# The first MLP's last token chunk: inner layer as block products by Strassen's scheme

**Trace summary.** One profiled execution on the slowest core, in us unless ns is written; L12 is line 12 of the kernel. 1 busy time (PEld: TensorE's weight loads), 2 busy tenths in 40 slices (PEclk: granted clock), 3 DMA queues, 4 the chain that ended last, 5 costly groups with the idle time before them and its releaser, 6 DMA issues.

```text
span 827.6 us, 12894 instructions
## 1 busy us (share of the span) xinstructions
PE 798.1 (96%) x4466; PEld 680.8 (82%) x4466; DVE 539.4 (65%) x1016; ACT 441.8 (53%) x962; POOL 440.9 (53%) x455
## 2 busy tenths in 40 slices
PE   5878899999999999999999999999999999999997
PEld 3667688888888888878888889999999888888886
DVE  6899685786965857777675342154439777767663
ACT  5898676675755645656545234325135444444431
POOL 6899377757754645456454313164534555555510
PEclk8898999999999999999999999999999999999999
DMA  5622258667675455364443458333300000000001
GB/s 160 177 81 70 100 173 282 200 217 237 199 252 191 131 185 174 118 198 145 165 143 128 153 171 312 128 127 127 126 5 0 26 26 27 27 13 26 26 21 43
DMA packets 68431, 105.71 MB, mean 128 GB/s; under 512 B 29072, under 2 KB 40336, under 8 KB 68240
## 3 DMA queue, kind: packets, MB, share of 16 engines
q1 hardware_dynamic: 68064, 104.85, 38.7%
q10 hardware_dynamic: 304, 0.05, 0.0%
HBM read 83.38 MB, written 21.50 MB: 127 GB/s over the span
## 4 chain that ended last, share of the span: by engine, by line
PE 86%; DVE 9%; issue 2%; ACT 1%; SPq 1%; DMA 1%; POOL 0%; POOLq 0%; DVEq 0%
PE banks L1578 23%; PE banks L1590 23%; PE banks L1733 10%; PE banks L1660 10%; PE banks L1554 6%; PE banks L1527 5%; PE banks L1478 4%; DVE pt_lo L1214 2%; PE banks L1720 2%; PE banks L1484 1%; DVE neg_max L1196 1%; PE banks L1544 1%; DVE k_lo L1158 1%; DMA q_raw<-in_q_t 1%; DVE phi L1163 1%
## 5 line engine op out<-in xcount | busy, mean ns | idle before, releaser
L1590 PE MATMUL banks<-g_hi,wr 128*128 128x512 f32 (+1 forms) x640 | 196.1, 375 | 0.5 <-POOL g_lo L758 0.4
L1590 PEld LDWEIGHTS banks<-g_hi,wr 128*128 128x128 f32 x640 | 118.4, 188 | 15.5 <-POOL g_lo L758 0.8
L1578 PE MATMUL banks<-xc_hi,wr 128*128 128x512 f32 x384 | 130.6, 401 | 0.0
L740 POOL TENSOR_SCALAR prob<-prob,inv_sum,gate_all 128x576 f32<-128x576 f32 (+2 forms) x144 | 106.2, 748 | 42.6 <-DVE inv_sum L1207 42.5
L758 POOL TENSOR_TENSOR g_lo<-gu,g_hi 128x512 fp32r<-128x512 f32 x48 | 63.7, 1326 | 116.8 <-ACT g_hi L937 116.7
L1590 PE MATMUL banks<-g_lo,wr 128*128 128x512 f32 (+1 forms) x320 | 117.5, 367 | 0.0
L895 ACT ACTIVATE pt_hi<-banks 128x512 fp32r<-128x512 f32 x144 | 71.7, 519 | 49.3 <-PE banks L1527 47.7
L1214 DVE TENSOR_TENSOR pt_lo<-banks,pt_hi 128x512 fp32r<-128x512 f32 x144 | 81.6, 586 | 6.7 <-ACT pt_hi L895 5.6
L888 ACT ACTIVATE prob<-banks,neg_max 128x576 f32<-128x576 f32 (+2 forms) x144 | 78.1, 549 | 13.2 <-DVE neg_max L1196 9.5
L1578 PEld LDWEIGHTS banks<-xc_hi,wr 128*128 128x128 f32 x384 | 72.2, 188 | 14.3
L1578 PE MATMUL banks<-xc_lo,wr 128*128 128x512 f32 x192 | 74.8, 390 | 0.0
(11 more groups left out here) (146 smaller groups left out, 1885.2 us busy)
## 6 DMA issues: line engine op xcount, KB each, us to landing
wr<-split_w SPq DMA_DIRECT2D x96, 512.0 KB, 3.4
split_w<-wr SPq DMA_DIRECT2D x32, 512.0 KB, 4.5
k_raw<-in_k_t SPq DMA_DIRECT2D x16, 288.0 KB, 3.3
out<-o SPq DMA_DIRECT2D x18, 256.0 KB, 2.0
q_raw<-in_q_t SPq DMA_DIRECT2D x16, 256.0 KB, 2.8
vm_raw<-in_v_main SPq DMA_DIRECT2D x16, 256.0 KB, 3.3
wr_raw<-in_w_in SPq DMA_DIRECT2D x16, 256.0 KB, 4.1
wr_raw<-in_w_out SPq DMA_DIRECT2D x16, 256.0 KB, 4.2
```

The costliest lines, as they stand in the source:

```text
L740: pool.tensor_scalar(pr, pr, inv_sum[i % 2][:, columns(t, h)], gate, ALU.mult, ALU.mult).then_inc(prob_done, 1)
L1578: mm = pe.matmul(out_bank, w[:, a, k], x[:, k], start=(i == 0), stop=(i == 3 * KC - 1))
L1590: mm = pe.matmul(out_bank, w[:, a, k], g, start=(i == 0), stop=(i == 11))
```

**Starting point.**

- time, median of 3 runs: 829.86 us
- profiled execution, time: 829.34 us
- its span: 827.6 us
- granted PE clock, mean share: 0.989
- PE busy in the span: 798.1 us (96%)
- DVE / ACT / POOL busy in the span: 539.4 / 441.8 / 440.9 us
- chain that ended last: PE / DVE: 86% / 9%
- DVE busy from 620 to 640 us: 18.88 of 20 us
- PE waits from 470 to 650 us, on other engines: 0.4 us

**Task.**

```python
def _moe_ref(x, w_in, w_out):            # x: 2304 x 512, w_in: 512 x 2048, w_out: 2048 x 512
    h = x @ w_in
    g = h * (1.0 / (1.0 + np.exp(-h)))
    return g @ w_out

def _moe2_ref(x, w_in, w_out, g_ln):     # w_in: 512 x 1024, w_out: 1024 x 512
    h = x @ w_in
    e = np.exp(h - h.max(-1, keepdims=True))
    solu = h * (e / (e.sum(-1, keepdims=True) + 1e-09))
    mu, var = solu.mean(-1, keepdims=True), solu.var(-1, keepdims=True)
    return ((solu - mu) / np.sqrt(var + 1e-06) * g_ln) @ w_out

x = attention(q, k, v, M_prev, z_prev, beta)   # 4 x 8 heads of 576 x 64, laid out as 2304 x 512
return _moe2_ref(_moe_ref(x, ...), ...)
```

**Patch.** The inner layer of the last chunk takes two feature blocks, two halves of the inner dimension and the two token halves at once: 8 pairs of 7 products, each of 6 matmuls of 384 columns. The token sums are made once (DVE), the weight sums for each pair (POOL), and both are split on chip (ACT the high, DVE or POOL the low parts); raw weights are loaded for it in eight sets. Three products of each pair are copied out of PSUM by ACT, and DVE adds them to others. The order of the stage is now LAST: pairs ("P") and output groups of eight tiles ("B", n). The second MLP's weight splits move behind the last pair, and six of the last group's eight tiles stand before pair 0 of the second MLP, two behind it. Cut to its core:

```diff
-EARLY = 29
+NPAIR3 = NF1 // 2
+LAST = [("P", 0), ("P", 1), ("P", 2), ("B", 0), ("P", 3), ("P", 4), ("B", 1), ("P", 5), ("P", 6), ("B", 2), ("P", 7), ("B", 3)]
+PRODUCTS3 = [(S2, T2, 2), (A11, B11, 0), (S1, T1, 1), (S3, T3, 2), (A12, B21, 0), (S4, B22, 1), (A22, T4, 2)]
+L6, L1, L5, L7, L2, L3, L4 = range(7)
+SETS3 = ((0, 1, 2), (3, 4, 5))
+WSET = (0, 1, 2, 1, 0, 1, 0, 1)
+OPEN3 = 5
+BEFORE_PAIR0 = 6
...
 # SP
+            def load_set(p, after):
+                if after is not None:
+                    sp.wait_ge(l_done, 7 * (after + 1))
+                s = WSET[p]
+                raw = w3_raw[s][:, 0:4].rearrange("p a k n -> p (a k n)")
+                sp.dma_start(raw, w1_in[:, 2 * p:2 * p + 2].rearrange("p j k n -> p (j k n)")).then_inc(w3_in[s], 16)
...
 # POOL
+            def sum_w3(p):
+                s = WSET[p]
+                a11, a12, a21, a22, s1, s2, s3, s4 = [w3_raw[s][:, n] for n in range(8)]
+                pool.wait_ge(w3_in[s], set_loads(p))
+                pool.tensor_tensor(s1, a21, a22, ALU.add).then_inc(w3_sum, 1)
+                pool.tensor_tensor(s3, a11, a21, ALU.subtract).then_inc(w3_sum, 1)
+                pool.wait_ge(w3_sum, 4 * p + 1)
+                pool.tensor_tensor(s2, s1, a11, ALU.subtract).then_inc(w3_sum, 1)
+                pool.wait_ge(w3_sum, 4 * p + 3)
+                pool.tensor_tensor(s4, a12, s2, ALU.subtract).then_inc(w3_sum, 1)
...
 # ACT
+            def w3_high(p):
+                s = WSET[p]
+                act.wait_ge(w3_in[s], set_loads(p))
+                act.activation(w3_hi[s][:, A11:A12 + 1], w3_raw[s][:, 0:2], ACT.Copy).then_inc(w3_hi_done, 1)
+                act.wait_ge(w3_sum, 4 * p + 4)
+                act.activation(w3_hi[s][:, A22:S4 + 1], w3_raw[s][:, 3:8], ACT.Copy).then_inc(w3_hi_done, 1)
+            def keep3(p, product):
+                act.wait_ge(l_done, 7 * p + product + 1)
+                if p:
+                    act.wait_ge(l_added, 3 * p - (product == L6))
+                act.activation(kept3[:, product], bank[SETS3[p % 2][PRODUCTS3[product][2]]][:, 0:CHL], ACT.Copy).then_inc(l_kept, 1)
...
 # DVE
+                if s == CHUNK_STARTS[NC] - 3:
+                    xs_add()                      # four sums of token blocks, 768 elements each
+                if s == CHUNK_STARTS[NC] - 2:
+                    for b in (T2, T1, T3, T4):
+                        xs_low(b)                 # their low parts
+                    w3_low(0)                     # low weights of pair 0: 512 and 1,280 elements
+            w3_low(1)
...
+                if kind == "P":
+                    if n == 1:
+                        w3_low(2)
+                    sum3(n, L5)
+                    add3(n, 1)
+                    sum3(n, L6)
+                    silu(h3_index(n, 0))
+                    add3(n, 2)
+                    silu(h3_index(n, 1))
+                    add3(n, 3)
+                    silu(h3_index(n, 2))
+                    late = n
...
+                else:
+                    for i in range(4):
+                        w2i_low(i)
+                    for i in range(BEFORE_PAIR0):
+                        add_y3(6 * KC + i)
+                        if i < 3:
+                            w2i_low(4 + i)
+                    pair_front(0)
+                    moments(0, 0)
+                    middle(1, 1)
+                    for i in range(BEFORE_PAIR0, 2 * KC):
+                        add_y3(6 * KC + i)
                     scale_ln(0, 0)
                     moments(1, 1)
                     scale_ln(1, 1)
...
 # PE
+            def last_product(p, m):
+                a, b, at = PRODUCTS3[m]
+                out = SETS3[p % 2][at]
+                if m == L6:
+                    pe.wait_ge(w3_split, 2 * p + 2)
...
+                elif m == L4:
+                    pe.wait_ge(l_added, 3 * p + 1)
+                elif m in (L7, L2, L3):
+                    pe.wait_ge(l_kept, 3 * p + {L7: 1, L2: 2, L3: 3}[m])
...
+                for k in range(HK):
+                    for w, x in ((hi, xs_hi[b]), (hi, xs_lo[b]), (lo, xs_hi[b])):
+                        mm = pe.matmul(bank[out][:, 0:CHL], w[:, k], x[:, k], ...)
...
-            for i in range(NM):
-                for half in range(2):
-                    mlp3(i, half)
-                if i == EARLY - 1:
+            for kind, n in LAST:
+                at = 2 * KC * n
+                if kind == "P":
+                    for m in range(7):
+                        last_product(n, m)
+                elif n < 3:
+                    for i in range(2 * KC):
+                        last_back(at + i, range(4))
+                else:
+                    for i in range(OPEN3):
+                        last_back(at + i, range(2))
+                    for i in range(OPEN3):
+                        last_back(at + i, range(2, 4))
+                    for i in range(OPEN3, BEFORE_PAIR0):
+                        last_back(at + i, range(4))
                     pe.wait_ge(w2i_split, T4)
                     pe.wait_ge(gu_done, HALL)
+                    y3_free(at + OPEN3 - 1)
                     for m in range(7):
                         pair_product(0, m)
+                    for i in range(BEFORE_PAIR0, 2 * KC):
+                        last_back(at + i, range(4))
```

More of the change, by code:

```diff
@@ L155 @@
 M1, M6, M5, M2, M7, M3, M4 = range(7)
+NPAIR3 = NF1 // 2
[4 more added lines that the diff above has]
+WSET = (0, 1, 2, 1, 0, 1, 0, 1)
+Y3 = [(g, m, half) for g in range(3) for m in range(KC) for half in (1, 0)] + [
+    (3, 0, 1), (3, 1, 1), (3, 2, 1), (3, 0, 0), (3, 1, 0), (3, 2, 0), (3, 3, 1), (3, 3, 0)]
+Y3_AT = {u: n for n, u in enumerate(Y3)}
+Y3_BANKS = (6, 7, 3, 4) * 6 + (6, 7, 0, 1, 2, 3, 6, 7)
+OPEN3 = 5
+BEFORE_PAIR0 = 6
+TILE3 = {(0, 0): 0, (1, 1): 1, (0, 1): 2, (1, 0): 3}
+TILES3 = [(0, 0), (1, 1), (0, 1), (1, 0)]
+RING3 = 4
+W2_ORDER = [T2, B11, T1, T3, B21, B22, T4]
 CHUNK_STARTS = [WOVEN_FROM + STEPS * BATCH * c + after for c, after in enumerate((11, 10, 10, 10))]
@@ L384, in attention_moe_moe2_kernel @@
[L384 to L388, removed]
+        XW = 4 * CHL
+        xs_at = at
+        xs, at = place("xs", [P, NB, XW], F32R, xs_at)
+        xs_raw, _ = place("xs_raw", [P, NB, XW], F32, xs_at)
+        xs_hi = [xs[:, b, 0:XW // 2].rearrange("p (k n) -> p k n", k=HK) for b in range(NB)]
@@ new lines, in attention_moe_moe2_kernel, with place_set @@
+        xs_lo = [xs[:, b, XW // 2:XW].rearrange("p (k n) -> p k n", k=HK) for b in range(NB)]
+        xs_sum = [xs_raw[:, b, XW // 2:XW].rearrange("p (k n) -> p k n", k=HK) for b in range(NB)]
+        g3_at = at
+        g3_hi, at = place("g3_hi", [P, 12, CHL], F32R, at)
+        g3_lo, at = place("g3_lo", [P, 12, CHL], F32R, at)
+        g3_end = at
+        def place_set(n, at):
+            lo, _ = place(f"w3_lo{n}", [P, 8, HK, P], F32R, at)
+            raw, at = place(f"w3_raw{n}", [P, 8, HK, P], F32, at)
+            hi, at = place(f"w3_hi{n}", [P, 7, HK, P], F32R, at)
+            return raw, hi, lo, at
@@ new lines, in attention_moe_moe2_kernel @@
+        w3_raw, w3_hi, w3_lo = [], [], []
+        w3_at = x_at, at, g_at
+        for n in range(3):
+            raw, hi, lo, end = place_set(n, w3_at[n])
+            w3_raw.append(raw); w3_hi.append(hi); w3_lo.append(lo)
+            assert end <= (g_at, at + 4 * NF2 * DM, th_at)[n]
+        w2_out_raw, _ = place("w2_out_raw", [P, NF2, DM], F32, x_at)
+        w2_out_lo, end = place("w2_out_lo", [P, NF2, DM], F32R, x_at)
+        assert end <= g_at
+        w2_out_hi, at = place("w2_out_hi", [P, NF2, DM], F32R, w3_at[1])
@@ new lines, in attention_moe_moe2_kernel @@
+        w2_in_raw, w2_in_lo = [], []
+        end = g_at
+        for b in range(NB):
+            if b < 5:
+                raw, _ = place(f"w2_in_raw{b}", [P, HK, 512], F32, end)
+                lo, end = place(f"w2_in_lo{b}", [P, HK, 512], F32R, end)
+            else:
+                raw, _ = place(f"w2_in_raw{b}", [P, HK, 512], F32, at)
+                lo, at = place(f"w2_in_lo{b}", [P, HK, 512], F32R, at)
+            w2_in_raw.append(raw); w2_in_lo.append(lo)
+        assert end <= th_at
@@ L391, in attention_moe_moe2_kernel @@
         bn, at = place("bn", [P, 2, 2, 6], F32, at)
[L392 to L400, removed]
+        w2_in_hi = [xs[:, b, 0:HK * 512].rearrange("p (k n) -> p k n", k=HK) for b in range(NB)]
+        y_hi = xs[:, :, HK * 512:HK * 640].rearrange("p a (k n) -> p a k n", k=HK)
+        y_lo = xs[:, :, HK * 640:HK * 768].rearrange("p a (k n) -> p a k n", k=HK)
+        y_raw = xs_raw[:, :, HK * 640:HK * 768].rearrange("p a (k n) -> p a k n", k=HK)
         u2, _ = place("u2", [P, 2, FF2], F32, th_at)
@@ L436, in h_bank, with h3_source @@
             return unit_bank(NM * (n // NF1) + H_AT[n % NF1])
+        def h3_source(p, q):
+            a, b, c = SETS3[p % 2]
+            return (bank[a][:, 0:CHL], kept3[:, 4], bank[b][:, 0:CHL], bank[c][:, 0:CHL])[q]
         def y_bank(c, g, m):
```

(214 more changed lines are left out.)

193 lines of the change are left out of this document (121 added, 72 removed).

**Predicted.** The prediction took TensorE to run without a gap where the change acts, with added costs where it waits for VectorE, ScalarE and GpSimd. 829.9 - 8.3 + 3 + 1.5 + 5.3 = 831.4, predicted 831 us, range 824 to 837.

**Effect.** The edit cost 3.6% of the run time.

The kernel with the change takes 859.08 us (median) where the kernel before took 829.53 beside it: the ratio is 1.0363, with a 95% interval of 1.0344 to 1.0382. The medians differ by 29.5 us. One of the four executions of the kernel before took 2000.07 us; it is in that median and not in the ratio.

A forecast was written before the change was run, and what follows sets the result against it.

The forecast's parts named there:

- The products: Last chunk's inner layer on TensorE: 384 products of 384 columns fall to 336, 0.173 us each, so 8.3 us go.
- The start: Start of the last chunk: VectorE's token sums, low parts and low weights delay the first product from 489.3 to 492.7, +3.
- Pair 5: Inside the pairs: copies and additions have about a microsecond of slack each, covered by the range; no term in the sum.
- Before pair 0 of the second MLP: Seven weight splits crowd into the last output group on VectorE, with the bank adds behind them: +1.5 us, an estimate.
- Behind pair 0: After the second MLP's pair 0: VectorE has about 20 us of work left, TensorE only 14.6 to fill it: +5.3.
- strongest way to the other side: Waits at both ends shrink to a third because VectorE's pieces overlap better than added up: about 825 us.

**Why the prediction was wrong.**

**The main cause.** The change takes 8.3 us of products off TensorE and keeps DVE busy for 56 us and POOL for 45 us more, with two-operand additions and splits that partly held each other up, and these ended later than TensorE needed them at four places. TensorE stood for 27.7 us in the last chunk and behind it, where it had stood for 0.4, and started again at a granted clock of 0.50 after each of the four long waits, which cost another 7.8. Undone on the chip, the causes come to this. Alone, putting POOL's weight sums of pair 6 ahead of four sums that were needed later made the stage 7.2 us shorter. Splitting the second MLP's output weights while DVE was idle made it 6.4 shorter. With these moves in place, taking POOL's work out of the first microseconds gave 7.3, and leaving out the low parts of the second MLP's inner weights, which the change puts behind its last pair, gave 5.5 more. With all of it the stage was 184.68 us, against 184.91 before the change and 214.20 with it; the last two steps leave work out, so they show causes and are no repair.

**The products: right.** The prediction took 48 products at 0.173 us, 8.3 us, off the path. Where nothing was waited for, the 84 products of two pairs took 14.56 us, 0.173 each, and pairs ran into one another without a gap.

**The start: the term was too small, +3 for some 10.** The prediction added DVE's durations, taken where POOL was idle, and had the first product at 492.7 us, 11.5 after DVE's last add before the token sums; it came at 497.17, and its wait of 7.8 us brought 2.6 us of slow clock. The step that failed was to add up DVE alone. Beside POOL the four low parts of tokens took 5.17 us and the low weights 2.29 and 3.08. With POOL's work at the start left out they took 3.55, 0.68 and 1.48, and the first product came 10.4 us after that add, so the sum held to about a microsecond. Loading the weights five microseconds earlier made DVE's token sums take up to 2.6 us for 0.95, since more of the two ran side by side, and gained nothing (858.73 us for 859.08). The Trainium skill, page "SBUF — State Buffer", section "Who interferes with whom", says that a VectorE instruction with two SBUF inputs contends with a GpSimd instruction that reads SBUF, and that the port pair the two share is locked for one of them at a time. The trace agrees: DVE's sum of two SBUF tiles of 384 elements took 0.55 us alone and 1.09 at 504.79 us beside POOL, while its addition of a PSUM bank to an SBUF tile took 0.56 wherever it stood.

**Pair 5: not foreseen, nothing for 9.0, the largest single miss.** The prediction gave the copies and additions within the pairs a microsecond of slack each. That was right for them, with 1.4 us of waits in all. But a pair also needs banks that the output group before it leaves free, and the add that frees one stood in DVE's queue behind low weights, which stood behind POOL's sums, 11.3 us of them (562.45 to 573.7) for weights that were wanted some 40 us later. The wait was 6.8 us, and 2.2 us of slow clock followed; with POOL's order changed it was 1.1, with no slow clock.

**Before pair 0 of the second MLP: right in kind, +1.5 for 5.3.** The splits crowd DVE as said, but beside POOL's token sums the first four took 7.17 us, 1.8 each, where one took 1.22 in the kernel before: 3.9 us of wait and 1.4 of slow clock. That these splits set the start of pair 0 is shown, since without them its wait was gone; how much of it is their lengthening beside POOL was not tested apart.

**Behind pair 0: right in kind, +5.3 for 9.4.** Three waits of 0.6, 1.6 and 5.6 us and 1.6 of slow clock. The prediction saw that too little is left for TensorE to do while DVE works, but the stretch of DVE that it took over from the kernel before holds the eight splits of output weights at the 6.0 us that they took there; beside POOL they took 8.10. They did not have to be there: moved to where DVE stood idle for 9.7 us, they cost nothing, and the 5.6 us wait was gone.

**The clock: no term.** Each of the four waits of 3.9 to 7.8 us was followed by products at half speed; the sum of the prediction counted waits alone. The Trainium skill, page "TensorE: Matmul & The Clock Gate", section "HAM oscillation — how this bites in real kernels", describes the same for bursts of matmuls that wait for DMA between them: the next burst starts at the slow clock. The trace agrees for waits on other engines: the granted clock was 0.50 behind each of the four. The prediction also gave 0.03 to a slowdown of over 2%: its strongest way to the other side let the waits shrink, none let them grow, and they grew.

What is not settled: some 2 us of the 29.3 in the stage are in no wait and no slow stretch that was counted. They lie in TensorE's busy time: it was busy for 186.48 us of the stage, where the 184.78 before less 8.3 would be 176.5, so 10.0 us more, of which the slow clock counted above is 7.8. An estimate: a listed wait begins where the last matmul's record ends, 0.16 us behind its place in the row (0.33 for 0.173), and with nine waits that is some 1.4 of them.

**What to carry to other kernels.**

When work moves from TensorE to other engines, look at DVE and POOL together, not at each alone: operations of DVE with two SBUF inputs and POOL's work beside them made one another longer here. Then follow each of the new operations in its queue and ask who stands behind it and for whom, above all adds that free a PSUM bank; two changes of order alone brought back 13.6 of 29 us. A long wait of TensorE has to be priced with the half clock behind it: the four here, of 3.9 to 7.8 us, cost 1.4 to 2.6 us more each.

**What was not expected of the hardware.**

DVE and POOL slow each other in both directions: POOL's sum of 256 elements took 0.73 us alone and up to 1.98 beside DVE's splits in the change (2.50 with POOL's work left out of the start, where the next pair's sums met a split), DVE's of 768 elements 0.95 and, with the weights loaded earlier, up to 2.60, while DVE's additions of a PSUM bank to 384 elements kept their 0.56 us.

The half clock does not follow from the length of a wait alone. The start of the chunk with POOL's work left out was seen in two executions, of kernels that are alike up to there, with the same wait of 2.28 us. In one the products behind it ran 0.32 us apart, in the other about 0.18 from the third on, and the first output group came 1.5 us sooner. What made the difference stays open. The first row of each, two products, on PE's timeline:

```profile
492.56 1.01 PE L1924 MATMUL banks<-xs,w_hi 128*128 128x384 f32 x2 [2.28 <-DVE w_lo L1461]
```
```profile
489.25 0.62 PE L1924 MATMUL banks<-xs,w_hi 128*128 128x384 f32 x2 [2.28 <-DVE w_lo L1465]
```
